# VectorE's first-layer loop in six-block bodies, with its chain of steps on constant semaphore values

**Profile.** How to read it: one execution, slowest core, us unless ns; L and a number is a source line. 1 busy time by engine, 2 the same in 40 slices (tenths; PEclk the granted TensorE clock), 3 DMA queues, 4 the chain that set the end, 5 groups by cost and what they waited for, 6 DMA issues and landing times. The chain is left out here.

```text
span 2719.4 us, 77561 instructions
## 1 busy us (share of the span) xinstructions
PE 2493.3 (92%) x21132; PEld 2139.0 (79%) x21133; DVE 1572.5 (58%) x5399; ACT 1138.1 (42%) x2732; POOL 841.9 (31%) x825
## 2 busy tenths in 40 slices
PE   6999529999999999999999959999999999999997
PEld 3666418888788878787878848888888888888886
DVE  5776767878788877788878843333333333333332
ACT  1555655555554555455555522323232222323232
POOL 0577643333333333333333311211111121212111
PEclk9999759999999999999999979999999999999999
DMA  8675753443333333333433742121212121221210
GB/s 265 214 241 167 257 151 74 104 103 102 98 102 99 98 91 101 100 99 93 104 100 83 237 140 52 48 52 47 52 46 52 46 54 44 51 50 48 49 47 23
DMA packets 332979, 270.86 MB, mean 100 GB/s; under 512 B 264705, under 2 KB 287245, under 8 KB 327313
## 3 DMA queue, kind: packets, MB, share of 16 engines
q1 hardware_dynamic: 298480, 163.89, 24.1%
q0 software_dynamic: 30944, 87.54, 10.1%
q10 hardware_dynamic: 3392, 17.84, 1.8%
HBM read 117.14 MB, written 101.87 MB: 81 GB/s over the span
## 5 line engine op out<-in xcount | busy, mean ns | idle before, releaser
L1463 PE MATMUL m_y_ps<-wall,m_h 128*128 x9888 | 1140.3, 276 | 49.7 <-DVE m_h L1674 24.2
L1439 PE MATMUL m_h_ps<-m_xT,wall 128*128 128x256 f16 x9888 | 1116.3, 273 | 37.6 <-DMA m_xT<-m_xparts 22.4
L1463 PEld LDWEIGHTS m_y_ps<-wall,m_h 128*128 128x128 f16 x9888 | 958.4, 98 | 195.3 <-issue 63.7
L1439 PEld LDWEIGHTS m_h_ps<-m_xT,wall 128*128 x9888 | 968.9, 98 | 152.9 <-issue 38.4
L1538 ACT ACTIVATE m_h<-m_h_ps 128x512 f16<-128x512 f32 x824 | 479.7, 599 | 883.2 <-PE m_h_ps L1439 881.5
L1674 DVE SCALAR_TENSOR_TENSOR m_h<-m_h_ps,m_h 128x512 f16<-128x512 f32 x824 | 550.2, 688 | 380.2 <-ACT m_h L1538 368.5
L1865 POOL DMA_INDIRECT out<-m_xout,m_dest x206 | 200.3, 972 | 908.1 <-ACT m_xout L1550 874.8
L1865 POOL DMA_INDIRECT rows<-m_xout,m_dest x206 | 229.8, 1115 | 490.7 <-DVE m_xout L1680 457.4
L535 POOL DMA_INDIRECT rows<-rowbuf,dest x192 | 206.5, 1076 | 91.1 <-issue 44.8
L1849 POOL TENSOR_TENSOR m_xparts<-m_xin,m_xparts 128x512 f16<-128x512 f32 x103 | 115.7, 1123 | 313.0 <-ACT m_xparts L1531 313.0
L1567 ACT ACTIVATE m_sq<-m_y_ps 128x256 f32<-128x256 f32 x206 | 77.1, 379 | 266.9 <-PE m_y_ps L1463 266.9
(11 more groups left out here) (226 smaller groups left out, 1746.2 us busy)
## 6 DMA issues: line engine op xcount, KB each, us to landing
m_xin<-rows SPq DMA_DIRECT2D x103, 258.0 KB
m_wf<-in_moe_w SPq DMA_DIRECT2D x32, 512.0 KB, 5.7
w_parts<-m_wparts SPq DMA_DIRECT2D x16, 1024.0 KB, 8.9
wall<-w_parts ACTq DMA_DIRECT2D x16, 1024.0 KB, 4.9
wall<-in_moe_w SPq DMA_DIRECT2D x28, 512.0 KB, 6.8
wall<-in_x_direct SPq DMA_DIRECT2D x7, 1536.0 KB, 11.5
wall<-in_x_mirror POOLq DMA_DIRECT2D x7, 1536.0 KB, 13.2
w2t<-in_w_turned SPq DMA_DIRECT2D x16, 512.0 KB, 4.0
```

The lines of the kernel that those rows point to most:

```text
L1439: last = t.matmul(h_ps[:, f // 2, f % 2, :], w[:, wp, c, f * P:(f + 1) * P], xT[:, par, xp, c, :], start=(n == 0), stop=(n == 3 * KC - 1))
L1463: last = t.matmul(y_ps[:, r, 0:cols], h[:, par, hp, f, r * P:(r + 1) * P], w[:, wp, f, 0:cols], start=(n == 0), stop=(n == 3 * FC - 1))
```

**Starting point.**

| what | value |
|---|---|
| median time of three runs | 2713.8 us |
| the profiled execution | 2721.19 us, its span 2719.4 us |
| PE busy | 2493.3 us (92%) |
| DVE busy | 1572.5 us (58%), 5399 instructions |
| ACT busy | 1138.1 us (42%) |
| POOL busy | 841.9 us (31%) |
| 500 to 1500 us (first layer), DVE busy in each 200 us | 158.3 to 162.5 us |
| 500 to 1500 us, PE busy in each 200 us | 185.7 to 192.8 us |
| 1700 to 2719 us (second layer), PE busy | 1004.3 of 1019 us |

**Reference program.**

```python
X = np.fft.fft(np.fft.fft(x, axis=1), axis=2).real       # 24576 rows x 256
# layer 1 (moe), layer 2 (moe2: logits of normalized rows / tau)
logits = x @ w_gate
expert_idx = np.argmax(logits, axis=1)
probs = softmax(logits)
for e in range(8):
    mask = expert_idx == e
    h = np.maximum(x[mask] @ w1[e], 0.0)                 # 256 -> 1024
    out[mask] = gate_w[mask, None] * (h @ w2[e])         # 1024 -> 256
```

**Patch.**

`Chain` is the helper that makes a VectorE operation increment a semaphore and then waits for the count. Its base was `per * index`, a value that needs a register inside a loop. Now the index is 0, the semaphore is cleared by `sem_clear` at the end of each block, and so every wait of the chain is for a constant. The three steps of the position chain join the epilogue chain (22 steps become 25). The weight chain is cleared once per weight in the same way. The loop over experts (seven passes of twelve blocks after one written out) becomes two nested loops, eight experts by two weights, with a body of six blocks. As the body is the same for both weights, the exponent that differs between them is a multiplication by a constant from a small tile `wexp`.

```diff
@@ Chain
-    def end(self):
+    def end(self, again=False):
         assert self.n == self.per, (self.n, self.per)
+        if again:
+            self.eng.sem_clear(self.sem)
@@ moe_phase
+        wexp = sb("wexp", [P, 2])
-    EP = 22 if first_layer else 1
+    EP = 25 if first_layer else 1
@@ epilogue_a
-                ch = Chain(dve, sm["ep"], EP, b)
+                ch = Chain(dve, sm["ep"], EP, 0)
...
-                    e_w, q_w = total
-                    dve.wait_ge(sm["w_all"], 2 * e_w + q_w + 1)
-                    tot = Chain(dve, sm["dvW"], 2 * SSTEPS, e_w)
-                    tot.n = SSTEPS * q_w
+                    dve.wait_ge(sm["w_all"], total + 1)
+                    tot = Chain(dve, sm["dvW"], SSTEPS + 1, 0)
@@ epilogue_c
-                ch = Chain(dve, sm["ep"], EP, b)
+                ch = Chain(dve, sm["ep"], EP, 0)
                 ch.n = 16
-                pos = Chain(dve, sm["pos"], 3, b)
...
-                pos.step(v.tensor_tensor(rt[:, 4, 0, :], base[:, 1, :], r_ps[:, 0:E], ALU.add))
-                pos.step(v.tensor_tensor(base[:, 1, :], base[:, 1, :], r_ps[:, E:2 * E], ALU.add))
-                pos.step(v.tensor_tensor(rt[:, 4, 1, :], rt[:, 4, 0, :], rt[:, 3, 0, :], ALU.add))
-                pos.end()
+                ch.step(v.tensor_tensor(rt[:, 4, 0, :], base[:, 1, :], r_ps[:, 0:E], ALU.add))
+                ch.step(v.tensor_tensor(base[:, 1, :], base[:, 1, :], r_ps[:, E:2 * E], ALU.add))
+                ch.step(v.tensor_tensor(rt[:, 4, 1, :], rt[:, 4, 0, :], rt[:, 3, 0, :], ALU.add))
...
-                ch.end()
+                ch.end(again=True)
@@ weight
-            def weight(e, i):
-                q, i = i // STEPS, i % STEPS
+            def weight(e, q, i):
                 if i == 2:
-                    ch = Chain(dve, sm["dvW"], 2 * SSTEPS, e)
-                    ch.n = SSTEPS * q + 1
-                    scale_of_sumsq(ch, nc, wmax[:, 3:4], (W1EXP, W2EXP)[q], wmax[:, 4:5])
-                    col = wscale[:, 2 + q, bass.ds(e, 1)] if not isinstance(e, int) else wscale[:, 2 + q, e:e + 1]
+                    ch = Chain(dve, sm["dvW"], SSTEPS + 1, 0)
+                    ch.n = 1
+                    scale_of_sumsq(ch, nc, wmax[:, 3:4], W1EXP, wmax[:, 4:5])
+                    ch.step(v.tensor_scalar(wmax[:, 3:4], wmax[:, 3:4], wexp[:, bass.ds(q, 1)], None, ALU.mult))
+                    col = wscale[:, 2:4, :].rearrange("p q e -> p (q e)")[:, bass.ds(E * q + e, 1)]
                     v.tensor_copy(col, wmax[:, 3:4]).then_inc(sm["w_scale"], 1)
+                    ch.end(again=True)
                 if i in (3, 4):
-                    dve.wait_ge(sm["w_hi"], 2 * (2 * e + q) + i - 2)
+                    dve.wait_ge(sm["w_hi"], 4 * e + 2 * q + (i - 2))
                     half = slice((i - 3) * HALF, (i - 2) * HALF)
-                    v.scalar_tensor_tensor(wparts[:, 1, half], wf[:, q, half], wmax[:, 3:4], wparts[:, 0, half],
+                    v.scalar_tensor_tensor(wparts[:, 1:2, half], wf[:, bass.ds(q, 1), half], wmax[:, 3:4], wparts[:, 0:1, half],
                                            ALU.mult, ALU.subtract).then_inc(sm["w_lo"], 1)
@@ VectorE's stream
+                v.memset(wexp[:, 0:1], 1.0)
+                v.memset(wexp[:, 1:2], float(2 ** (W2EXP - W1EXP))).then_inc(sm["exps_in"], 1)
+                dve.wait_ge(sm["exps_in"], 1)
...
-                def group(e):
-                    for i in range(GROUP):
-                        step(GROUP * e + (4 + i), i % 2, (GROUP // 2) * e + (2 + i // 2),
-                             total=(e, i // STEPS) if i % STEPS == 2 else None)
-                        weight(e, i)
-
-                group(0)
-                with dve.Fori(1, E) as e:
-                    group(e)
+                with dve.Fori(0, E) as e:
+                    with dve.Fori(0, 2) as q:
+                        for i in range(STEPS):
+                            step(GROUP * e + STEPS * q + (4 + i), i % 2, STEPS * e + (STEPS // 2) * q + (2 + i // 2),
+                                 total=2 * e + q if i == 2 else None)
+                            weight(e, q, i)
```

More of the change, by code:

```diff
@@ L1315, in moe_phase @@
             "sp_passed", "x_hi", "x_lo", "rows_hi", "rows_lo", "rows_end", "sumsq", "root", "fac", "exp", "cnt", "tri",
-            "pos", "ready", "w_in0", "w_in1", "w_sumsq", "w_all", "w_scale", "w_hi", "w_lo", "w_out", "dvW", "winv",
+            "exps_in", "ready", "w_in0", "w_in1", "w_sumsq", "w_all", "w_scale", "w_hi", "w_lo", "w_out", "dvW", "winv",
             "table", "table_ps", "pad_out", "pad_out_sp")
     sm = {n: sem(f"m{layer}_" + n) for n in names}
-    EP = 22 if first_layer else 1
+    EP = 25 if first_layer else 1
     def at(tensor_slice, idx):
```

**Effect.** About level: a run takes 0.24% more time than it did.

The changed kernel took 2722.12 us (median of 12 runs, 2713.68 to 2727.38) beside 2714.78 us for the kernel before on the same chip: a ratio of 1.0024, 95% interval 1.0013 to 1.0035. So it became slower by 0.24%, some 6.5 us by the ratio, where 12 us less was forecast.

A forecast was written before the change was run, and what follows sets the result against it. The prediction took TensorE to set the pace, with VectorE close behind. 24 us from the chain, less 8 for turns and 4 for the first expert, gave 12 us less: 2702 us, range 2672 to 2725 us (8 in 10).

The forecast's parts named there:

- TensorE sets the pace and VectorE runs close behind: Where the change acts: 48 first and 48 second matmuls a block; TensorE waits 24.2 and 18.5 us for VectorE.
- the second layer passes the difference on: After the changed part: second-layer instructions are the same, so the 12 us less should reach the end in full.
- the 7.5 us an expert put down to waits on register values: Expert loop: 140.1 us looped against 132.7 written out, 7.5 us an expert, some 52 us over seven.
- The forecast of 3.5 us an expert for the constants: Chain's waits, 25 of about 40 a block: under half of the 7.5 us, giving 24 us over seven experts.
- The idle time of 0.85 us ahead of a block as register work that the change removes: VectorE after its own last copy, with nobody to wait for: register work, counted as part of the 7.5 us.
- Nine more turns of the loop at a cost of 8 us: Loop body passed 16 times instead of 7; a body half as long turns more cheaply, so about 8 us lost.
- the 1.5 us of TensorE's time: At a loop turn: TensorE's estimated loss behind VectorE's 3.83 us in issue, about 1.5 us.
- The first expert, now looped, giving back 3 to 4 us: First expert's twelve blocks, written out before: looping them costs 3 to 4 us, entered as 4 in the sum.
- the way to a slower kernel that the prediction named: Nested loop: nine turns at 2 us, first expert 7.5 us, chain gains only 10; 2729 us; slower by over 0.3%: 0.22.

The follow-up runs named there:

- two bad places against a good one: Changed kernel with first expert written out, plain (ratio 1.0146) and with 100 memsets ahead (1.0119), against the same with 38 memsets (0.9996), each to the kernel before.
- the 498-instruction body: Changed kernel with its chains back on register values and nothing cleared, nested six-block loop kept: 2774.96 us, ratio 1.0210 to the kernel before.

**Why the prediction was wrong.**

**The main cause of the measured outcome.** The chain's register values cost little, so there was little to win, and the nested loop gave more than that away, mostly by sending more of VectorE's small operations into GpSimd's subtraction. With the constant chain alone, in the old twelve-block loop, the kernel took 6.2 us less (ratio 0.9977); with the whole change it took 6.5 us more (1.0024). The nested loop and what belongs to it thus cost 13 us. Two parts of this are measured, and they overlap. The first expert, which is no longer written out, is one: with it written out again, and the loop in as good a place of the instruction stream, the ratio to the kernel before was 0.9996, 7.6 us better. The other is VectorE's time in three small operations that GpSimd's subtraction on the input holds up, 103.5 us before, 121.3 after, and 98.4 with the constant chain alone, so it is the nested loop that adds to it. With the subtraction put behind them, the kernel before took 36 us less and the changed kernel 46, and the changed kernel was then 4 us ahead of the kernel before, within the noise, in place of 6.5 us behind: ten microseconds of difference, more than the whole outcome. Against them stands what the new loop saved, the stalls at six turns. Why 82 operations meet the subtraction in place of 59 isn't shown. VectorE reaches them at other moments in the changed kernel; the new waits on two counters ahead of its operations on the weights (12.0 us of idle, 4.0 before) may be part of that.

**TensorE sets the pace and VectorE runs close behind: right.** Each run that freed VectorE shortened TensorE's waits for VectorE and ScalarE, and the end with them. These waits were 66.0 us in the kernel before, 57.2 with the constant chain alone, 37.1 with the subtraction moved; 69.0 in the changed kernel, 31.8 with the subtraction moved. That the second layer passes the difference on was right too: from the last sum of the weights to the end the two profiles differ by under 3 us (1224.1 before, 1226.8 after).

**The step that failed: the 7.5 us an expert put down to waits on register values.** The prediction took the 7.5 us between an expert written out and one in the loop for the price of waits on register values. The comparison was sound (132.7 us written out, 140.1 looped) but its cause was, for the larger part, another. The duration of one operation gave it away in the trace of before: the tau step took 0.228 us in all twelve blocks written out, and 1.055 us at the median in twelve looped ones. With GpSimd's subtraction moved away the looped expert took 135.6 us with all its register waits in place, against 132.5 written out. Steps of the chain start 0.20 to 0.21 us apart with and without register values; about 280 of its register instructions stood in the body of the kernel before, and they didn't lengthen this distance. The forecast of 3.5 us an expert for the constants is the term that was mis-sized: alone they gave 6.2 us over all seven, 0.9 us an expert.

**The idle time of 0.85 us ahead of a block as register work that the change removes: wrong.** The prediction counted it as part of what the change could win. It is 0.87 us in the changed kernel, and 0.86 with the constant chain alone. In VectorE's compiled stream the load of the block's expert into a register and the waits on other engines stand there, and the change took neither away.

**Nine more turns of the loop at a cost of 8 us: wrong in sign, by luck of place.** The changed kernel's fifteen turns have no stall. Nor was a turn that stalls as cheap as the 1.5 us of TensorE's time that the prediction gave it: from one sum of the weights to the next the loop before took 70.3 to 73.1 us with a turn and 67.0 to 69.8 without. With 64 harmless instructions ahead of the loop, and no other difference, each turn stalls 4.0 to 5.1 us and the kernel takes 2768.7 us, 41 us more than unshifted by the two ratios (1.0175 against 1.0024), 2.7 us a turn at the end. With the first expert written out, two bad places against a good one give 3.1 and 2.6 us a turn. So the change as it was written came within 7 us of the kernel before only because its loop happened to begin in a good place, and for the same reason its time lies within the range of 2672 to 2725 us that was given.

**The first expert, now looped, giving back 3 to 4 us: right in kind, too small.** Looping it took 5.3 us more in the trace, and the run with it written out again was 7.6 us better. Of the way to a slower kernel that the prediction named, the small gain of the chain and 7.5 us for the first expert came true, and turns at 2 us each didn't.

The Trainium skill has a rule for the turns. The page "Runtime: NRT & Kernel Launch", section "Instruction fetch mechanics", says that a taken branch whose target isn't in the current window of two pages has to wait for a fetch, and that the pages are of 16 KiB. The trace agrees with the first part (4 to 5 us in issue, and 131 to 152 packets of 8 KB on queue 14 in place of 61 to 66). Two pages of 16 KiB, 256 instructions each in that section, don't fit the runs as the whole rule: they would let a body of 348 stall at 91 places in a row out of 256, and this one stalled at two places 100 apart. There the measurement decides.

It has one for the held operations too. The page "Advanced Engine Details and Errata", section "Miscellaneous Facts", says that GpSimd shares a read and a write interface with VectorE and conflicts with those of its instructions that run in a 2-port performance mode or have two inputs in SBUF. The trace agrees: the two products of two tensors in SBUF are held for some 0.8 us. The tau step reads one tensor and a column of factors, and a copy of 128x4 values, which reads one tensor alone, took 1.10 us in place of 0.17; which of the two conditions each of them meets, no run here shows. The reciprocal, with one tensor too, kept its 0.17 us.

**What to carry to other kernels.**

Before a slow loop is put down to register arithmetic, compare the duration of each small operation in the slow and in the fast stretch: one that takes 1.06 us in place of 0.23 names another engine, and one wait that moved that engine's work was worth 36 to 46 us here, where the rewrite of the waits was worth 6. Whenever a loop's code changes, read the issue idle at its turns and the packets of the instruction queue: a body of 348 instructions cost 2.6 to 3.1 us of the end at every turn or nothing at all, by its place alone. So compare two versions of a loop with the same place, or try both with a few instructions put ahead.

**What the runs showed of the hardware.**

- A loop of VectorE with 348 instructions is fetched again at every turn or never, as its start in the stream falls: never at 878 and 1518 (both leave 110 when divided by 128), always at 942, 1480 and 1580 (46, 72 and 44). That it has to lie in three pieces of 128 fits all five, and so does the 498-instruction body, which was always fetched. Where the pieces begin wasn't measured; pieces of 128 would have to begin at a remainder between 74 and 110 to fit.
- A turn that fetches keeps VectorE in issue for 3.8 to 5.7 us.
- Register instructions for waits, some 23 a block in the chain, hide almost wholly behind operations of 0.17 us: without them the kernel took 6.2 us less over 84 looped blocks.
- A GpSimd subtraction of 128x512 (1.12 us) holds some of VectorE's small operations on SBUF until it ends: products of two tensors (0.85 us in place of 0.16), the step with a column of factors (1.06 in place of 0.23), a copy (1.10 in place of 0.17). It leaves the reciprocal (0.17 us) alone, and the operations that read PSUM (the low half of h kept its 1.29 us for two).
